# Moving two more half results through DRAM instead of turning them on TensorE, with their visits at other half slots

**Trace summary.** How to read it: one execution, slowest core, us unless ns; L and a number is a source line. 1 busy time by engine, 2 the same in 40 slices (tenths; PEclk the granted TensorE clock), 3 DMA queues, 4 the chain that set the end, 5 groups by cost and what they waited for, 6 DMA issues and landing times.

```text
span 937.8 us, 22727 instructions
## 1 busy us (share of the span) xinstructions
PE 918.3 (98%) x10150; PEld 767.6 (82%) x10150; DVE 616.4 (66%) x927; ACT 299.4 (32%) x564; POOL 49.4 (5%) x38
## 2 busy tenths in 40 slices
PE   6989999999999999999999999999999999999998
PEld 4889888888888878888888888888888888888887
DVE  6878989878878977786456975444445445445443
ACT  5765433433243233316332322122212212211211
POOL 0000000000000000000027730000000000000000
PEclk8999999999999999999999999999999999999999
DMA  6793053046026303500243220010010100000000
GB/s 195 232 233 88 14 177 103 3 132 198 28 77 179 102 3 122 169 34 3 69 150 100 88 101 1 1 67 1 26 43 1 67 1 1 34 1 0 35 1 35
DMA packets 30578, 68.29 MB, mean 73 GB/s; under 512 B 3376, under 2 KB 13232, under 8 KB 30480
## 3 DMA queue, kind: packets, MB, share of 16 engines
q1 hardware_dynamic: 30480, 66.84, 23.1%
HBM read 54.24 MB, written 12.58 MB: 71 GB/s over the span
## 4 chain that ended last, share of the span: by engine, by line
PE 57%; DVE 0%; issue 0%; DVEq 0%
PE banks L1273 27%; PE banks L1257 27%; PE banks L1130 1%; PE banks L1180 0%; PE banks L1291 0%; PE banks L1157 0%; PE banks L1143 0%; DVE A L909 0%; DVE y2T L1020 0%; DVE y2T L1023 0%; DVEq L323 0%; DVE own L903 0%
## 5 line engine op out<-in xcount | busy, mean ns | idle before, releaser
L1273 PE MATMUL banks<-gh,wsp 128*128 128x512 f32 (+1 forms) x1236 | 393.6, 376 | 0.4 <-DVE gl L988 0.2
L1273 PEld LDWEIGHTS banks<-gh,wsp 128*128 128x128 f32 x1236 | 228.1, 188 | 42.6 <-DVE y2T L1020 0.6
L1273 PE MATMUL banks<-gl,wsp 128*128 128x512 f32 (+1 forms) x618 | 230.5, 373 | 0.9 <-issue 0.9
L993 DVE SCALAR_TENSOR_TENSOR pos<-pos,banks 128x512 f32<-128x512 f32 x96 | 66.0, 688 | 174.9 <-ACT pos L690 174.9
L690 ACT ACTIVATE pos<-banks,three 128x512 f32<-128x512 f32 x96 | 66.3, 690 | 286.8 <-PE banks L1257 286.8
L1257 PE MATMUL banks<-xh_even,wsp 128*128 128x512 f32 (+1 forms) x672 | 153.1, 363 | 0.7 <-ACT xh_even L642 0.5
L1257 PE MATMUL banks<-xh_odd,wsp 128*128 128x512 f32 x576 | 147.6, 392 | 0.0
L1273 PEld LDWEIGHTS banks<-gl,wsp 128*128 128x128 f32 x618 | 116.4, 188 | 20.8 <-issue 1.1
L1257 PEld LDWEIGHTS banks<-xh_even,wsp 128*128 128x128 f32 x672 | 114.3, 188 | 20.8 <-ACT xh_even L642 1.1
L1257 PEld LDWEIGHTS banks<-xh_odd,wsp 128*128 128x128 f32 x576 | 107.1, 188 | 22.2
L977 DVE SCALAR_TENSOR_TENSOR pos<-neg,minus_slopes,pos 128x512 f32<-128x512 f32 (+1 forms) x112 | 78.5, 701 | 59.8 <-ACT pos L681 59.8
(11 more groups left out here) (99 smaller groups left out, 642.8 us busy)
## 6 DMA issues: line engine op xcount, KB each, us to landing
stage<-in_w_dram SPq DMA_DIRECT2D x32, 384.0 KB, 3.7
W<-in_w_dram SPq DMA_DIRECT2D x12, 448.0 KB, 3.6
K<-in_k_dram SPq DMA_DIRECT2D x12, 448.0 KB, 3.7
R<-in_r_dram SPq DMA_DIRECT2D x12, 448.0 KB, 6.7
V<-in_v_dram SPq DMA_DIRECT2D x12, 384.0 KB, 3.2
xin<-x_dram SPq DMA_DIRECT2D x6, 768.0 KB, 4.7
rt<-in_rt_dram SPq DMA_DIRECT2D x8, 384.0 KB, 4.3
KU<-in_kt_dram SPq DMA_DIRECT2D x8, 384.0 KB, 3.5
```

The costliest lines, as they stand in the source:

```text
L993: nc.vector.scalar_tensor_tensor(out=pos[:, j], in0=pos[:, j], scalar=6.0, in1=psum[i % HR], op0=ALU.min, op1=ALU.mult).then_inc(g_ready, 1)
L1273: last = nc.tensor.matmul(psum[YBANK + window][:, 0:n], w_[a][:, window * 128:(window + 1) * 128], g_[b], start=(f == 0 and j == 0), stop= ...
```

**Starting point.**

| | before |
|---|---|
| median of 3 runs | 939.7 us (938.49 to 940.86) |
| profiled execution, its own time | 939.7 us |
| its span | 937.8 us |
| granted TensorE clock, mean | 0.996 |
| TensorE matmul busy | 918.3 us, 98% |
| VectorE busy | 616.4 us, 66% |
| ScalarE busy | 299.4 us, 32% |
| 56 to 84 us: PE / DVE busy, DMA share | 25.49 / 19.81 us of 28, 0.72 |
| 84 to 118 us | 31.98 / 31.54 us of 34, 0.06 |
| 118 to 140 us | 21.05 / 18.44 us of 22, 0.55 |
| 140 to 200 us | 60.00 / 51.80 us of 60, 0.24 |

**Task.**

```python
for t in range(S):
    cur = einsum('bhd,bhe->bhde', u[None] * kt, vt)
    y[:, :, t] = einsum('bhd,bhde->bhe', rt, state + cur)
    state = wt[:, :, :, None] * state + einsum('bhd,bhe->bhde', kt, vt)
...
x = ascontiguousarray(y.transpose(0, 2, 1, 3)).reshape(B * S, H * D)
h = x @ w_in                                   # 384 -> 2048
x = (maximum(h, 0) + alpha * minimum(h, 0)) @ w_out
h = x @ w2_in
out = (h * minimum(maximum(h + 3, 0), 6) / 6) @ w2_out
```

**Patch.** Of the four half results that TensorE turned, (0, 0) and (1, 1) stay; (0, 1) and (1, 0) now take the trip through DRAM. Step 1's visits `kv` of the second half, `y` of the first and `y` of the second move from half slots 19, 21, 24 to 18, 19, 23; the two `t` visits without TensorE work are put at slot 25. For the trip of (0, 1) SyncE's queue gets four writes and a read ahead of the loads of `V` and `R` for step 1's second half.

```diff
-    AT_FIRST = (0, 4, 7, 10, 13, 14, 15, 16, 18, 20)
-    AT_SECOND = (-8, -6, 0, 4, 8, 11, 13, 14, 15, 16, 19, 21, 22, 24, 25)
+    AT_FIRST = (0, 4, 7, 10, 13, 14, 15, 16, 18, 25)
+    AT_SECOND = (-8, -6, 0, 4, 8, 11, 13, 14, 15, 16, 18, 19, 25, 23, 25)
...
-    def turned_by_pe(c):
-        return c < 2
+    TURNED = ((0, 0), (1, 1))
+
+    def turned_by_pe(c, g):
+        return (c, g) in TURNED
...
-        def moved_x(g):
-            return x32[:] if g else Yt[:].rearrange("p n k i -> p (n k i)").rearrange("p (k i) -> p k i", k=KW)
+        def moved_x(c, g):
+            return x32[:] if g or c < 2 else Yt[:].rearrange("p n k i -> p (n k i)").rearrange("p (k i) -> p k i", k=KW)
...
                 load_w(1, 1)
                 load_ru(1, 1)
+                move_y(0, 1)
+                read_x(0, 1)
                 load_v(1, 1)
                 load_r(1, 1)
...
                         move_y(N, 0)
                         read_x(N, 0)
                         move_y(N, 1)
+                    elif not turned_by_pe(N, 0):
+                        move_y(N, 0)
+                        read_x(N, 0)
                     if c < NC:
                         load_rn(c, 0)
...
-                        if turned_by_pe(c):
+                        if turned_by_pe(c, g):
                             return psum[at[a]][rows:rows + TB, p * D:(p + 1) * D]
                         return psum[at[a]][rows:rows + D, p * TB:(p + 1) * TB]
...
-                        first, second = (tokens, features) if turned_by_pe(c) else (features, tokens)
+                        first, second = (tokens, features) if turned_by_pe(c, g) else (features, tokens)
...
                 def visit(c, x):
-                    if x[0] == "t" and not turned_by_pe(c):
+                    if x[0] == "t" and not turned_by_pe(c, x[2][0]):
                         return
```

More of the change, by code:

```diff
@@ L58, in near_at, with turned_until, moved_at @@
         return 2 * (c - 2) + g + 1
-    def turned_by_pe(c):
-        return c < 2
+    TURNED = ((0, 0), (1, 1))
+    def turned_by_pe(c, g):
+        return (c, g) in TURNED
+    def turned_until(c, g):
+        return sum(t <= (c, g) for t in TURNED)
+    def moved_at(c, g):
+        return 2 * c + g - sum(t < (c, g) for t in TURNED)
     MOVED = range(2, NC)
@@ L127, in y_copied, with reads_of @@
     def y_copied(c, g):
-        return 6 * c + 3 * (g + 1) if turned_by_pe(c) else 12 + 4 * (c - 2) + 2 * (g + 1)
+        return 2 * (2 * c + g + 1) + turned_until(c, g)
     def x_split(c, g):
-        return 4 * c + 2 * (g + 1) if turned_by_pe(c) else 8 + 2 * (c - 2) + g + 1
-    def moved_at(c, g):
-        return 2 * (c - 2) + g
+        return 2 * c + g + 1 + turned_until(c, g)
+    def reads_of(c, g):
+        return sum(not turned_by_pe(n, g) for n in range(c))
     def added_at(c, g, b):
@@ L392, in move_y @@
                         sp.wait_ge(yt_ready, y_copied(c, g) - 1 + a)
-                        if a == 0 and c > 2:
-                            sp.wait_ge(x_read[g], 16 * (c - 2))
+                        if a == 0 and reads_of(c, g):
+                            sp.wait_ge(x_read[g], 16 * reads_of(c, g))
                         for half in range(2):
@@ L400, in read_x @@
                     sp.wait_ge(y_written, 64 * (moved_at(c, g) + 1))
-                    if c > 2:
+                    if (c, g) == (2, 0):
+                        sp.wait_ge(x_filled, len(TURNED))
+                    elif (c, g) == (1, 0):
+                        sp.wait_ge(xl_ready, x_split(0, 1))
+                    elif c:
                         sp.wait_ge(xl_ready, x_split(c - 1, g))
-                    else:
-                        sp.wait_ge(x_filled, 4)
-                    sp.dma_start(moved_x(g), y_mid[g].rearrange("(k p) i -> p k i", p=128)).then_inc(x_read[g], 16)
+                    sp.dma_start(moved_x(c, g), y_mid[g].rearrange("(k p) i -> p k i", p=128)).then_inc(x_read[g], 16)
                 def store(N, to):
@@ L620, in copy_y @@
                     if c or g:
-                        act.wait_ge(x_filled, 2 * c + g)
+                        act.wait_ge(x_filled, turned_until(c, g) - 1)
                     for a, n, rows, to in Y_BLOCKS[:2] if is_first(c, x[2]) else Y_BLOCKS:
@@ L628, in keep_y @@
                     result_filled(act, c, g)
-                    act.wait_ge(y_written, 64 * moved_at(c, g))
+                    if moved_at(c, g):
+                        act.wait_ge(y_written, 64 * moved_at(c, g))
                     for a in range(2):
@@ L634, in split_moved @@
                 def split_moved(c, g):
-                    act.wait_ge(x_read[g], 16 * (c - 1))
-                    nc.scalar.copy(x_group(xh, c, g), moved_x(g)).then_inc(xh_ready, 1)
+                    act.wait_ge(x_read[g], 16 * (reads_of(c, g) + 1))
+                    nc.scalar.copy(x_group(xh, c, g), moved_x(c, g)).then_inc(xh_ready, 1)
                 def copy_x(c, x):
                     g = x[2][0]
-                    act.wait_ge(x_filled, 2 * c + g + 1)
+                    act.wait_ge(x_filled, turned_until(c, g))
                     for n in range(2):
@@ L656, in after @@
                         copy_kk(c, x)
-                    elif x[0] == "y" and turned_by_pe(c):
+                    elif x[0] == "y" and turned_by_pe(c, x[2][0]):
                         copy_y(c, x)
@@ L660, in after @@
                         keep_y(c, x[2][0])
-                    elif x[0] == "t" and turned_by_pe(c):
+                    elif x[0] == "t" and turned_by_pe(c, x[2][0]):
                         copy_x(c, x)
@@ L868, in low_x @@
                     for n in range(2):
-                        dve.wait_ge(xh_ready, 4 * c + 2 * g + n + 1)
+                        dve.wait_ge(xh_ready, x_split(c, g) - 1 + n)
                         nc.vector.tensor_tensor(x_cols(xl, c, g, n), turned(pair_banks(c, x)[n]),
@@ L918, in low_moved @@
                     dve.wait_ge(xh_ready, x_split(c, g))
-                    nc.vector.tensor_tensor(x_group(xl, c, g), moved_x(g), x_group(xh, c, g).bitcast(f32),
+                    nc.vector.tensor_tensor(x_group(xl, c, g), moved_x(c, g), x_group(xh, c, g).bitcast(f32),
                                             ALU.subtract).then_inc(xl_ready, 1)
@@ L961, in after @@
                         next_state(c, x)
-                    elif kind == "t" and turned_by_pe(c):
+                    elif kind == "t" and turned_by_pe(c, gs[0]):
                         low_x(c, x)
@@ L1088, in bank_free @@
                     else:
-                        of_step = [y for y in visits_of(c) if y[0] != "t" or turned_by_pe(c)]
+                        of_step = [y for y in visits_of(c) if y[0] != "t" or turned_by_pe(c, y[2][0])]
                         at = of_step.index(x)
-                        before = STEP[-2] if c - 1 in MOVED else SECOND[-1] if c == 1 else STEP[-1]
+                        before = STEP[-2] if c - 1 in MOVED else SECOND[-2] if c == 1 else STEP[-1]
                         emptied(pe, c, of_step[at - 1]) if at else emptied(pe, c - 1, before)
@@ L1208, in turn_y @@
                         pe.wait_ge(loaded_eye, 16)
-                    pe.wait_ge(yt_ready, 6 * c + 3 * (g + 1))
+                    pe.wait_ge(yt_ready, y_copied(c, g))
                     at = pair_banks(c, x)
@@ L1229, in visit @@
                         results(c, x)
-                    elif turned_by_pe(c):
+                    else:
                         turn_y(c, x)
@@ L1340, in tokens_first, with swapped @@
         return x.reshape(B, NQ, 2, NC, 128, D).transpose(3, 4, 0, 1, 2, 5)[2:].reshape(NC - 2, 128, B * NQ * 2 * D).copy()
+    def swapped(x, g):
+        x = x.copy()
+        x[:, :, g] = x[:, :, g].transpose(0, 1, 3, 2, 4).copy()
+        return x
     def next_rows(x):
@@ L1390 @@
     y[2:] = y[2:].reshape(NC - 2, 128, 3, 2, 2, 2, 64).transpose(0, 1, 2, 3, 5, 4, 6).reshape(y[2:].shape)
+    for c, g in ((0, 1), (1, 0)):
+        y[c] = swapped(y[c].reshape(128, 3, 2, 2, 2, 64), g).reshape(y[c].shape)
     y[0] = halves_by_block(y[0].reshape(128, 3, 2, 2, 2, 64), (0, 1, 3, 4, 2, 5)).reshape(y[0].shape)
```

**Effect.** About level: a run takes 0.27% more time than it did.

The changed kernel takes 943.04 us (median of 6 runs, 941.52 to 944.12), the kernel before 939.67 us (938.49 to 940.86) beside it; the ratio is 1.0027, 95% interval 1.0016 to 1.0039. The change costs 2.5 us by the ratio, 3.4 us by the medians.

A forecast was written before the change was run, and what follows sets the result against it. TensorE was taken to bound the kernel (918 of 938 us busy), with VectorE close behind where the change acts. A gain of about 1.9 us against 2.4 us added gave +0.5 us: 940.2 us, between 938.3 and 943.0.

The forecast's parts named there:

- the balance behind it: Whole change: worth what it takes from TensorE's order, about 1.9 us, less what it makes TensorE wait for, 2.4 us.
- the sum: Whole kernel: -1.9 us for removed transposes and waits, +2.4 us for TensorE falling behind, giving +0.5 us, within the noise.
- 2.4 was forecast: Step 1, between `kv` and the first half's results: one hidden tile instead of two tiles; TensorE falls behind about 2.4 us.
- The gain of the second trip: Second removed visit of six transposes: saves 0.57 us and 0.39 us of waiting for the copy ahead of it.
- The wait of 0.4 us ahead of the remaining transposes: Second half's results come one half slot earlier, which should end the wait of about 0.4 us before the transposes that stay.
- The gain of the first trip: First removed visit of six transposes: held the next matmuls back from 70.50 to 71.07, so 0.57 us saved.
- R, which was forecast to land barely in time: First trip moves R's load from 68.36 to about 76; R is needed at 81.58, so it lands barely in time.
- The clearly slower case: First trip late behind queued loads, R or x 3 us late, VectorE and TensorE wait: 943.5 us; slower by over 0.3%: 0.15.

**Why the prediction was right, and what it left out.**

The main cause of the slower time is that the change moved three visits of step 1 forward by one or two half slots. With them back at 19, 21 and 24 and both trips kept, the kernel took 939.17 us against 942.54 us of the changed kernel and 940.58 us of the kernel before on the same chip; the stretch from step 1's second turned keys to the second hidden tile of the next unit fell from 27.30 to 25.32 us (25.97 before). The trips through DRAM are not the cause: the second by itself shortened that stretch by 1.12 us and left the time within noise (ratio 0.9995), the first by itself left it within noise too (ratio 1.0012, 0.9999 to 1.0024).

- Forecast: 0.5 us slower, 940.2 us, between 938.3 and 943.0, most likely within 0.3%. Measured beside the kernel before: 2.5 us slower by the ratio (1.0027, 1.0016 to 1.0039), 3.4 us by the medians. The direction held, and so did the balance behind it: the visits put forward cost more than the transposes gave back. The size did not: the cost is at least five times the sum, and the width of the range covered it. The kernel before times the ratio is 942.2 us, inside; the median of 943.04 us is just past the upper end. That part is luck.
- That TensorE would begin the first half's results no sooner, since VectorE's chain sets the end of the state, was right: they began 9.58 us behind the second turned keys, before 9.72. Waits of 0.83 us (for the first state) and 1.22 us (for the second) appeared, 2.05 us where 2.4 was forecast; with only the slots moved the same two were 0.83 and 1.23 us.
- The gain of the second trip was sized about right: 0.57 us of transposes and 0.39 us of waiting before it were forecast, and the stretch was 1.12 us shorter with this trip alone. The wait of 0.4 us ahead of the remaining transposes went as forecast, and came back with the old slots.
- The gain of the first trip, forecast as 0.57 us, was not there: with that trip alone the part behind it, from the state's products in the results of (0, 1) to step 1's second turned keys, took 49.25 us, before 49.29. ScalarE's cast of x, and its wait for DRAM, stand directly before its scaling of r for TensorE's next visit, and VectorE is held up as well. TensorE's wait for VectorE at the head of the next unit grew from 0.19 us to 0.3 to 0.9 us in four of the five profiled executions with this trip. That part took 48.85 us, 0.4 us less than before, where ScalarE didn't wait for x, and 51.64 us, 2.4 us more, where it waited 2.50 us; of these about 1.8 us are TensorE's wait and 1.5 us the lower clock behind it.
- What the sum left out is what lies behind TensorE's order. The waiting hidden tile is also VectorE's next work, so VectorE stood idle for 4.04 us, used up the 1.91 us that it had to spare before, and was late when the next unit needed `xl`. At that border TensorE waited 1.0 us for VectorE in one execution of the changed kernel, and 1.41 us for x in the other. With SyncE's later loads held back until the read had landed, x was in time and the 1.0 us for VectorE stayed (stretch 27.10 us). For this stretch alone the forecast's terms give 1.0 us (2.4 less 0.57, 0.39 and 0.4), and 1.3 to 1.4 us were measured: the waits for the state were 0.35 us smaller than forecast, and hid most of the border wait that was missing from the sum.
- R, which was forecast to land barely in time, was issued at 75.85 us, as estimated, landed 6.4 us later and was used at 83.63, 1.4 us behind its landing; VectorE didn't wait for it in any profiled execution. The clearly slower case, a trip that comes late, did not happen in the two profiled executions of the changed kernel. It did happen in the one of the kernel with both trips at the old slots, where x was 2.50 us late.
- Not explained: the spans of the changed kernel's two profiled executions are 2.7 and 3.7 us above the one before, and the stretch has only 1.4 and 1.3 us of that. Most of the rest lies ahead of every visit that changed its place in step 1. In the first, 1.55 us had gone before the results of (0, 1) began, with a granted clock of 0.56 to 0.59 where it was 0.80 to 0.86; in the second, 0.92 us had gone by then and 1.18 us went inside these results, at an idle time whose cause the profile doesn't show. With one or two profiles of a kernel this can't be told from chance, so it is not put down to the change.

**What to carry to other kernels.**

When a visit is put forward in an in-order engine, ask first what it waits for: if another engine's unbroken chain sets that, it starts no sooner, and the work that used to lie in between becomes a wait. Then ask what that displaced work was feeding: here it was the next tile of the engine just waited for, so the wait was paid again later. When a result is moved to DRAM and back, leave its visits where their waits were covered, as in the kernel with the old slots, and look at what stands behind the cast that has to wait for the read. Count a wait of TensorE at more than its length where its granted clock falls behind it: a wait of 1.82 us was followed here by 1.5 us lost to the lower clock.

**What the runs showed of the hardware.**

The same trip took different times in the same place. In the ten trips of these two half results the write of 96 KB to DRAM landed in 2.1 to 2.6 us (median of the four writes of a trip) in nine and in 3.2 us in one, and the read of 384 KB in 3.1 to 3.7 us in nine and in 5.5 us in one; the time from first write to issue of the read was once 6.4 us, where the writes were the slow ones, instead of 3.6 to 4.5. The Trainium skill, "DMA: Bandwidth & Descriptors", section "Anatomy of one DMA — SWDGE (gpsimd) path", gives for another path than this one a fixed part of about 2.0 us plus bytes over 436 GB/s, which would be an estimate of 2.2 us for the write and 2.9 us for the read. Nine of the ten writes agree, the tenth is 1.0 us above; the reads are 0.2 to 0.8 us above, and the 5.5 us is outside it.

The clock granted to TensorE in the first 30 us differed between executions of the same code: from 10 to 20 us it was 0.56 in one execution of the changed kernel and 0.83 in the other.

Later it fell twice, each time behind a wait of TensorE. Behind 1.82 us of idle time it was 0.50 from 82 to 84 us, and behind 4.25 us of idle time 0.50 from 138 to 142 us.
